# Making the second expert's low weight parts after attention instead of during it

**Profile.** The page is one execution under the profiler, slowest core; times in us unless marked ns, Lnnn a source line. Parts: engine busy times, 40 slices in busy tenths (PEclk is TensorE's granted clock), DMA queues, the critical chain, the costliest instruction groups (busy, mean ns, idle before and its releaser), DMA issues.

```text
span 1466.1 us, 25552 instructions
## 1 busy us (share of the span) xinstructions
PE 1367.1 (93%) x8296; PEld 1162.9 (79%) x8297; DVE 616.4 (42%) x1471; ACT 538.4 (37%) x1026; POOL 417.8 (28%) x368
## 2 busy tenths in 40 slices
PE   6999899889882899999999999998689999999999
PEld 5878778778772788888888888887579998999898
DVE  5877877887854111111111111111464434343432
ACT  4666666666551222222222222222122232222222
POOL 5443364364332004150432505220541010101000
PEclk9999999999985899999999999999799999999999
DMA  6545355454423216464463755531622010101000
GB/s 188 156 128 157 112 172 160 125 177 144 127 70 124 71 37 228 129 228 157 157 208 109 240 175 163 190 125 37 206 87 65 0 64 0 64 0 64 0 22 22
DMA packets 67531, 171.88 MB, mean 117 GB/s; under 512 B 9232, under 2 KB 13456, under 8 KB 67472
## 3 DMA queue, kind: packets, MB, share of 16 engines
q0 software_dynamic: 25792, 79.70, 17.0%
q1 hardware_dynamic: 27856, 66.23, 14.1%
q10 hardware_dynamic: 13824, 25.17, 5.3%
HBM read 143.51 MB, written 27.53 MB: 117 GB/s over the span
## 4 chain that ended last, share of the span: by engine, by line
PE 87%; DVE 5%; DMA 3%; POOL 2%; issue 2%; ACT 1%; ACTq 1%; POOLq 0%; DVEq 0%; SPq 0%
PE ps L1011 6%; PE ps L1086 6%; PE ps L1088 6%; PE ps L1087 6%; PE ps L1097 5%; PE ps L1099 5%; PE ps L1098 5%; PE ps L1026 5%; PE ps L1164 4%; PE ps L1163 4%; PE ps L1162 4%; PE ps L1146 4%; PE ps L1148 4%; PE ps L1147 4%; PE ps L1002 3%; PE ps L1003 2%
## 5 line engine op out<-in xcount | busy, mean ns | idle before, releaser
L428 POOL TENSOR_TENSOR w_lo<-w_raw,w_hi 128x1024 fp32r<-128x1024 f32 x64 | 153.3, 2403 | 148.6 <-DMA w_hi<-chunks 110.5
L868 DVE TENSOR_TENSOR ht_lo<-ps,ht_hi 128x512 fp32r<-128x512 f32 x86 | 55.4, 686 | 259.5 <-ACT ht_hi L468 259.5
L731 DVE TENSOR_REDUCE row_max<-ps 128x1 f32<-128x576 f32 x160 | 120.6, 754 | 85.8 <-PE ps L1003 83.5
L493 ACT ACTIVATE e_sb<-ps,stat,exp_scale 128x576 f32<-128x576 f32 x160 | 133.9, 837 | 27.0 <-DVE stat L742 26.8
L1086 PE MATMUL ps<-w_hi,xb_hi 128*128 x344 | 140.6, 409 | 2.5 <-DVE xb_lo L862 2.5
L1097 PE MATMUL ps<-w_hi,ht_hi 128*128 x344 | 139.6, 406 | 2.5 <-DVE ht_lo L868 2.5
L1087 PE MATMUL ps<-w_lo,xb_hi 128*128 x344 | 136.8, 398 | 0.0
L1088 PE MATMUL ps<-w_hi,xb_lo 128*128 x344 | 136.6, 397 | 0.0
L1099 PE MATMUL ps<-w_hi,ht_lo 128*128 x344 | 135.9, 395 | 0.0
L1098 PE MATMUL ps<-w_lo,ht_hi 128*128 x344 | 135.8, 395 | 0.0
L1146 PE MATMUL ps<-xt_hi,w_hi 128*128 (+1 forms) x384 | 132.4, 345 | 3.3 <-DVE xt_lo L901 1.7
(11 more groups left out here) (178 smaller groups left out, 2601.6 us busy)
## 6 DMA issues: line engine op xcount, KB each, us to landing
w_raw<-chunks SPq DMA_DIRECT2D x80, 512.0 KB, 3.6
w_hi<-chunks POOLq DMA_DIRECT2D x16, 2048.0 KB, 12.0
xb<-x_routed ACTq DMA_DIRECT2D x45, 256.0 KB, 2.8
y_routed<-y_sb ACTq DMA_DIRECT2D x43, 256.0 KB, 2.2
k_raw<-k SPq DMA_DIRECT2D x32, 288.0 KB, 3.1
q_pair<-q POOLq DMA_DIRECT2D x32, 288.0 KB, 3.8
k_hi<-k POOLq DMA_DIRECT2D x32, 288.0 KB, 4.6
w_hi<-chunks POOLq DMA_DIRECT2D x16, 512.0 KB, 6.9
```

**Timings so far.**

- median of 3 runs: 1459.73 us (1458.94 to 1460.99)
- the profiled execution: 1467.72 us, span 1466.1 us
- TensorE busy: 1367.1 us (93%)
- VectorE, ScalarE, GpSimd busy: 616.4, 538.4, 417.8 us
- low part of one chunk on GpSimd (L428, 64 of them): 2403 ns mean
- load of one raw chunk, 512 KB, from issue to landing: 3.6 us median
- 0 to 110 us: TensorE, GpSimd busy: 95.24, 56.03 us
- 320 to 415 us: TensorE, GpSimd busy: 88.26, 45.44 us
- 450 to 480 us: TensorE, VectorE, GpSimd busy: 1.51, 15.64, 9.73 us
- 480 to 600 us: TensorE busy, granted clock: 118.55 us, 0.98
- chain of work that ended last: TensorE 87%, VectorE 5%, DMA 3%

**Task.**

```python
scores = scale * np.matmul(q, k.transpose(0, 1, 3, 2))          # 4 batches, 8 heads, 576 x 64
thresh = np.max(scores, axis=-1, keepdims=True) - tau
scores = np.where(scores >= thresh, scores, -1000000000.0)
...                                                             # softmax
x = attn @ v                                                    # 2304 tokens x 512
...                                                             # top 2 of 8 by noisy logits
for e in range(E):
    for k in range(2):
        mask = top2[:, k] == e
        h = np.maximum(x[mask] @ w1[e], 0.0)                    # 512 -> 1024
        out[mask] += top2_w[mask, k, None] * (h @ w2[e])        # 1024 -> 512
h = x @ w_in                                                    # 512 -> 2048
g = np.where(h > 0.0, h, alpha * (np.exp(np.minimum(h, 0.0)) - 1.0))
return (g @ w_out).astype(np.float32)
```

**Modification.** Only the first expert's eight low chunks are made in attention, one at every fourth head; the high parts of both experts are still loaded there. The second expert's low chunks are made by GpSimd behind the last scatters, with their raw loads taken from SyncE's loop over the later sets, which starts after the first block of tokens has been loaded. `w_lo` is allocated behind the attention buffers' scope, with its first slot kept free below them, so its second slot lies where attention's buffers were; `e_sb` and `p_sb` move behind the other large buffers.

```diff
-    PRE = NB * 4
+    PRE = NB * 2
+    assert PRE == NCH
...
-        w_lo = sb("w_lo", [P, SLOTS * WCOLS], F32R)
...
         a = ExitStack()
+        sb("w_lo_first", [P, WCOLS], F32R, a)
         q_raw = sb("q_raw", [DH, S], F32, a)
...
         a.close()
 
+        w_lo = sb("w_lo", [P, SLOTS * WCOLS], F32R)
...
-                    if h % 2 == 0:
-                        c = b * 4 + h // 2
-                        sp.wait_ge(sm["chunk_lo"], CREDIT + b * 4 + max(h // 2 - 1, 0))
-                        sp.dma_start(w_raw[:, (h // 2) % 2, :], chunks[bass.ds(c, 1), :, :])\
-                          .then_inc(w_raw_ld[(h // 2) % 2], 16)
+                    if h % 4 == 0:
+                        c = b * 2 + h // 4
+                        sp.wait_ge(sm["chunk_lo"], CREDIT + b * 2 + max(h // 4 - 1, 0))
+                        sp.dma_start(w_raw[:, h // 4, :], chunks[bass.ds(c, 1), :, :])\
+                          .then_inc(w_raw_ld[h // 4], 16)
...
-                if h % 2 == 0:
+                if h % 4 == 0:
+                    lo = b * 2 + h // 4
                     pool.wait_ge(w_hi_ld[0], 16 * (c + 1))
-                    pool.wait_ge(w_raw_ld[(h // 2) % 2], CREDIT + 16 * (b * 2 + h // 4 + 1))
-                    split_chunk(c, (h // 2) % 2, col)
+                    pool.wait_ge(w_raw_ld[lo % 2], CREDIT + 16 * (lo // 2 + 1))
+                    split_chunk(lo, lo % 2, bass.ds(lo * CH, CH))
...
             scatter(x_rows[(NB - 1) % 2], 0, 2 * NT, idx_last)
+            def low_parts(e, par):
+                for i in range(NCH):
+                    pool.wait_ge(w_raw_ld[i % 2], CREDIT + 16 * (e * (NCH // 2) + i // 2 + 1))
+                    split_chunk(e * NCH + i, i % 2, slice((par * NCH + i) * CH, (par * NCH + i + 1) * CH))
+
...
+            pool.wait_ge(sm["o_done"], CREDIT + 3 * H * NB)
+            pool.wait_ge(w_hi_ld[0], 16 * 2 * NCH)
+            low_parts(1, 1)
             pool.wait_ge(sm["tab_done"], CREDIT + 4)
```

More of the change, by code:

```diff
@@ L121, in build_program @@
         v_sb = sb("v_sb", [P, 2, KB + 1, DH], F32, a)
-        e_sb = sb("e_sb", [P, 2, S], F32, a)
-        p_sb = sb("p_sb", [P, 2, NT * P], F32, a)
         pt = sb("pt", [P, 2, KB, P], F32, a)
@@ L126, in build_program @@
         fold = sb("fold", [P, DH], F32, a)
+        e_sb = sb("e_sb", [P, 2, S], F32, a)
+        p_sb = sb("p_sb", [P, 2, NT * P], F32, a)
         x_rows = [sb(f"x_rows{i}", [P, NT, D], F32, a) for i in range(2)]
@@ L424, in weight_set @@
                 pool.wait_ge(w_hi_ld[1], 32 * (e - 1))
[L425 to L430, removed]
+                low_parts(e, par)
+            pool.wait_ge(sm["o_done"], CREDIT + 3 * H * NB)
+            pool.wait_ge(w_hi_ld[0], 16 * 2 * NCH)
+            low_parts(1, 1)
             pool.wait_ge(sm["tab_done"], CREDIT + 4)
```

**Forecast.** TensorE was taken to set the pace in attention. With 0 us there, the moved subtractions in time for the second expert and TensorE's start on the blocks unchanged, the sum was 0 us: 1459.5 us, between 1456.5 and 1462.5 us.

**After the run.** The kernel needs nearly the same time, 0.46% less.

The changed kernel takes 1453.23 us, median of nine runs (1446.21 to 1456.05), against 1459.73 us (1456.50 to 1463.86) before. The ratio is 0.9954 with a 95% interval from 0.9933 to 0.9975, so the change gives 0.46% or about 6.5 us, between 3.6 and 9.8 us by the interval. The profiled execution took 1453.69 us, with a span of 1452.1 us. The two profiled executions lie 14 us apart, twice as far as the medians, so a part of their difference is not the change's.

A forecast was written before the change was run, and what follows sets the result against it.

The forecast's parts named there:

- The attention stretch gains nothing: In attention: eight subtractions, 19 us of GpSimd, and eight 512 KB loads leave, already covered by waits for scores; 0 us.
- The eight subtractions behind the scatters fit ahead of the second expert: Behind the last scatter: low parts complete near 517 us, needed near 542 us, about 25 us to spare.
- TensorE's start on the blocks is left alone: At the hand-over: TensorE's start at 477.64 us hangs on the scatters and first block's load, which the change leaves alone.
- Slower by disturbance of the first blocks, 1464 us: First expert's blocks: moved loads and subtractions disturb or come late, TensorE waits some 4 us; slower by over 0.2%: 0.13.

**Why the prediction was wrong.**

I forecast 1459.5 us, between 1456.5 and 1462.5 us, with three chances in four for a difference within 0.2% and 0.12 for what came, faster by more. The kernel took 1453.23 us, 0.46% less. The main cause: before the change, in the three batches that run the router of the batch before, GpSimd made a weight's low part directly behind its two splits of the seventh head. Small VectorE operations of the router, which picks the experts, were caught in the second of these splits and stood until the subtraction behind it had ended, 3.62 us at most instead of 0.2 us. TensorE waited 8.8 us in all for `taken`, the router's table of the experts that each token takes (5.5 us in a second execution). With that one subtraction per batch made at the next head, and nothing else of the change, the kernel took 1452.41 us, a ratio to the kernel before of 0.9949, where the full change gave 0.9954 and, measured a second time, 0.9944. With three such subtractions put back into the changed kernel at the same head the gain was gone (0.9996); with the same three at the third head it stayed (0.9927).

- **The attention stretch gains nothing, since TensorE waited for GpSimd only once, for 12.2 us at the start: wrong, and this is the step that failed.** The 12.2 us stayed, and GpSimd indeed only waited longer for the scores (99.5 instead of 81.0 us). But I took an engine's cost for others to be the waits that name it. GpSimd delayed VectorE without any semaphore between them, so the waits of TensorE named VectorE: 8.8 us for `taken` and 7.5 us for the masked scores. Both stood in the view that I used. The operations that were caught are not among the costliest groups of the profile's page either; only the line of `taken` by itself shows 200 ns as the median and 3578 ns as the longest of the four times that it ran, one per batch.
- **The eight subtractions behind the scatters fit ahead of the second expert: right.** They were done 26.9 us after the first load was issued, for which I had put 28 us. The second expert's first product began near 526 us, 25 us later, and TensorE had no wait for them. The forecast had put that need 12 us ahead of GpSimd's release for the third set, by two products of 24 matmuls each; the release came at 538.5 us, 12.6 us behind it.
- **TensorE's start on the blocks is left alone: right in kind.** The first block's transpose still came 21.4 us after TensorE's last work (before 21.6 us). It all happened earlier, by what attention gained.
- **Slower by disturbance of the first blocks, 1464 us: did not happen.** A small cost may be there. Eight executions were profiled: both kernels twice, and four kernels between them. From the first block's transpose to the end, the four with the second expert's low parts made behind attention took 989.4 to 989.9 us, the four with all of them made in attention 987.6 to 988.5 us, about 1.7 us less at the means. Half of it is no disturbance of the first blocks: from the last transposes of tokens to the end it is 457.7 to 457.8 us against 456.7 to 457.0 us, long after the last moved subtraction. What still differs there is where the buffers lie. No run isolates that, so the cause stays open.
- **The size.** TensorE's waits for VectorE in attention, `taken` and masked scores together, were 16.3 and 12.6 us in the kernel before, 13.3 and 14.5 us in the two other kernels without the gain, 9.1 and 12.1 us in the changed kernel, and 8.2 and 8.4 us in the two others with the gain. The means are 14.2 and 9.5 us, so 4.7 us of the 6.5 us stand in these rows; less the 1.7 us above, the rows fall short of the measured gain by some 3.5 us. One profile of a kernel catches one execution, and the waits within one kernel differ by as much as 3.7 us, so I leave this remainder open. It is attention that got faster: up to the first transpose behind it the four executions without the gain took 436.6, 432.9, 429.2 and 431.7 us, and the four with it 426.2, 430.9, 424.1 and 425.4 us, 5.9 us less at the means. The clock does not make that difference, for over the first 424 us the granted clock was 0.98, 0.97, 0.98 and 0.98 in the first four and the same in the other four.

What stays open besides: with the subtraction only held until `taken` was made, which put it off by 1.06, 1.05 and 0.23 us, the kernel did not get faster (0.9992, 0.9966 to 1.0018), though TensorE's waits for `taken` were down to 0.8 us. Its trace shows the waits gone elsewhere, to the masked scores (12.5 us), where the next head's splits caught two other small operations in a row in all three batches. That is read from one trace only. The changed kernel shows the same meetings in its slowest execution, with 12.1 us of such waits and 1462.98 us. It fits the cause, but it was not tried which of those meetings costs what, and no run shows why the held subtraction should bring them in every batch.

The 14 us between the first two profiles would have overstated the gain. Of them 5.1 us lie in the hand-over, where TensorE's granted clock had fallen to 0.50, the lower level of 1.2 GHz, before the last tiles were done in one execution (it was busy 12.85 of the 15 us in which the clock fell) and after them in the other. Second executions gave 39.9 us for that stretch with the old kernel and 40.7 us with the new one, and a kernel without the gain had 36.6 us when its clock fell late.

**What to carry to other kernels.**

When work is moved off an engine, look for operations of the other engines that got longer beside it, and not only for waits that name it: here the gap between the shortest and the longest time of the same small operation was the sign. Back-to-back GpSimd instructions on SBUF are best kept out of stretches in which VectorE runs short SBUF operations on which TensorE waits. Here moving one subtraction of 2.4 us per batch by one head was worth as much as moving eight out of attention with a new layout of the buffers; putting it off by about 1 us was worth nothing. A moved instruction meets other work at its new place, so the new place has to be read from a trace too. And when two profiles differ by more than the medians do, take a second profile of each before the difference is explained.

**What the runs showed of the hardware.**

- Some short VectorE operations that begin inside a GpSimd instruction wait for its end, and in one place also for that of the instruction behind it. In the eight profiles five operations were caught in a split of q with a weight subtraction directly behind it; all five ended only with that subtraction, after 3.26 to 3.73 us. The 32 that were caught in a split of k ended with it, after 1.40 us at most, though the split of q followed without a gap: in the kernel before, one began at 294.43 us and ended at 295.71 us, with the split of k that ended at 295.69 us, while that of q had begun at 295.65 us. Where the split of q was the last of the row, the operation caught took 1.40 us at most. What makes the difference, no run shows. The Trainium skill, page "SBUF — State Buffer", section "Who interferes with whom", has the pair of ports held for one instruction, the other engine's being blocked for it; the traces agree that it blocks, and with these five operations the block went on through one further instruction.
- VectorE's large operations, with their scores in PSUM, did not get longer beside GpSimd: in the kernel before, the masking of 576 columns took 0.81 us at 206.19 us as elsewhere (0.80 to 0.82 us over 160 tiles), while GpSimd split q until 206.85 us and then began a weight subtraction. The operations that got longer have all their inputs in SBUF, but that alone did not make them longer: the reciprocal of five elements took 0.19 us at 295.75 us, inside a split of q, and the tensor_reduce of 40 elements took 0.19 us inside the splits too. What was caught were tensor_tensor, scalar_tensor_tensor and tensor_scalar operations and casts.
- The collisions change from one execution of a kernel to the next: of the changed kernel, one had 9.1 us of waits for the masked scores and took 1453.69 us, another 12.1 us and 1462.98 us.
